# Row-sum reciprocals of an attention and two-MLP kernel sent to their columns through DRAM instead of through TensorE

**Trace summary.** The page is one execution under the profiler, slowest core; times in us unless marked ns, Lnnn a source line. Parts: engine busy times, 40 slices in busy tenths (PEclk is TensorE's granted clock), DMA queues, the critical chain, the costliest instruction groups (busy, mean ns, idle before and its releaser), DMA issues.

```text
span 700.0 us, 12405 instructions
## 1 busy us (share of the span) xinstructions
PE 684.3 (98%) x5056; PEld 672.0 (96%) x5056; DVE 389.2 (56%) x572; ACT 370.8 (53%) x620; POOL 348.9 (50%) x370
## 2 busy tenths in 40 slices
PE   7999999999999999999999999999999999999998
PEld 6988998999999989999999999999999999999997
DVE  4989999999989874342127545203442315545401
ACT  4877887888788884553234333323553324433320
POOL 5787776766777422444334434443444342534440
PEclk9999999999999999999999999999999999999999
DMA  7427426071533121322222232324222231322221
GB/s 172 121 51 169 101 70 162 9 170 37 134 90 81 61 61 46 91 76 90 86 83 63 89 91 77 91 90 143 91 76 90 76 91 46 106 91 78 89 62 67
DMA packets 28920, 62.47 MB, mean 89 GB/s; under 512 B 3776, under 2 KB 4416, under 8 KB 28864
## 3 DMA queue, kind: packets, MB, share of 16 engines
q1 hardware_dynamic: 27344, 58.96, 31.0%
q10 hardware_dynamic: 1520, 2.72, 1.2%
HBM read 59.31 MB, written 2.36 MB: 88 GB/s over the span
## 4 chain that ended last, share of the span: by engine, by line
PE 86%; DVE 6%; POOL 3%; ACT 2%; DMA 1%; issue 1%; SPq 0%; POOLq 0%; DVEq 0%
PE ps L753 20%; PE ps L751 20%; PE ps L750 20%; PE ps L696 8%; PE ps L683 7%; PE ps L673 5%; PE ps L674 5%; DVE prob L495 3%; PE ps L706 1%; POOL kt L289 1%; DVE big_lo L502 1%; DMA q_raw<-in_qT 1%; DVE o_t L525 1%; DMA k_raw<-in_kT 1%; POOL q_sum L271 1%
## 5 line engine op out<-in xcount | busy, mean ns | idle before, releaser
L328 POOL TENSOR_TENSOR w_lo<-k_raw,w_hi 128x512 fp32r<-128x512 f32 x136 | 177.9, 1309 | 269.4 <-ACT w_hi L346 269.1
L750 PE MATMUL ps<-xt_hi,w_hi 128*128 128x288 f32 x640 | 178.3, 293 | 0.7 <-DVE o_t L531 0.7
L751 PE MATMUL ps<-xt_lo,w_hi 128*128 128x288 f32 x640 | 177.9, 294 | 0.0
L753 PE MATMUL ps<-xt_hi,w_lo 128*128 128x288 f32 x640 | 137.0, 295 | 0.0
L346 ACT CAST w_hi<-k_raw 128x512 fp32r<-128x512 f32 x136 | 83.5, 614 | 96.9 <-PE ps L753 93.9
L751 PE MATMUL ps<-big_lo,w_hi 128*128 128x288 f32 x448 | 124.5, 294 | 0.0
L750 PE MATMUL ps<-big_hi,w_hi 128*128 128x288 f32 x448 | 124.3, 292 | 0.0
L750 PEld LDWEIGHTS ps<-xt_hi,w_hi 128*128 128x128 f32 x640 | 120.2, 188 | 0.9 <-issue 0.8
L751 PEld LDWEIGHTS ps<-xt_lo,w_hi 128*128 128x128 f32 x640 | 120.2, 188 | 0.1
L495 DVE TENSOR_SCALAR_CACHE_REDUCE prob<-ps 128x1152 f32<-128x1152 f32 x72 | 97.5, 1354 | 19.8 <-PE ps L674 16.6
L352 ACT CAST big_hi<-ps 128x512 fp32r<-128x512 f32 (+1 forms) x144 | 88.5, 641 | 28.4 <-PE ps L683 26.9
(11 more groups left out here) (69 smaller groups left out, 896.1 us busy)
## 6 DMA issues: line engine op xcount, KB each, us to landing
k_raw<-in_w_stream SPq DMA_DIRECT2D x136, 256.0 KB, 2.5
k_raw<-in_kT SPq DMA_DIRECT2D x31, 288.0 KB, 4.5
q_raw<-in_qT SPq DMA_DIRECT2D x30, 288.0 KB, 5.9
v_raw<-in_v SPq DMA_DIRECT2D x16, 288.0 KB, 6.5
out_x<-prob ACTq DMA_DIRECT2D x8, 288.0 KB, 2.3
q_raw<-in_qT SPq DMA_DIRECT2D x2, 224.0 KB, 5.0
k_raw<-in_kT ACTq DMA_DIRECT2D x1, 288.0 KB, 3.7
q_raw<-in_qT SPq DMA_DIRECT2D x2, 64.0 KB, 3.9
```

The lines of the kernel that those rows point to most:

```text
L328: g.tensor_tensor(w_lo[:, s, :], w_raw[:, s, :], w_hi[:, s, :].bitcast(F32), ALU.subtract).then_inc(w_ready.sem, 1)
L750: mm(dst[:, half], wh, x_h[:, half], start=start, stop=False)
L751: mm(dst[:, half], wh, x_l[:, half], start=False, stop=False)
L753: done = mm(dst[:, half], wl, x_h[:, half], start=False, stop=stop)
```

**Timings so far.**

| | us |
|---|---|
| time, median of 3 runs | 703.15 (699.92 to 703.23) |
| profiled execution, its own time | 702.08 |
| profiled execution, span | 700.0 |
| TensorE busy | 684.3 (98%) |
| VectorE busy | 389.2 (56%) |
| ScalarE busy | 370.8 (53%) |
| GpSimd busy | 348.9 (50%) |
| TensorE busy from 118 to 150 us (32 us of attention) | 31.71 |
| VectorE busy in the same stretch | 29.47 |
| GpSimd busy in the same stretch | 22.98 |

**Computes.**

```python
q_pool = q.reshape(B, H, S // 2, 2, D).mean(axis=3)
scores = scale * np.matmul(q_pool, k.transpose(0, 1, 3, 2))
scores = scores - np.max(scores, axis=-1, keepdims=True)
attn = np.exp(scores)
attn = attn / (np.sum(attn, axis=-1, keepdims=True) + 1e-09)
x = np.matmul(attn, v)            # heads side by side: 512 columns
h = x @ w_in                      # 512 -> 2048
x = softplus(h) @ w_out           # 2048 -> 512
xn = x / rms(x) * rms_g
out = (silu(xn @ w_gate) * (xn @ w_val)) @ w_out2
```

**Modification.** Once a pair's row sums are complete, VectorE takes one over them in one piece of nine columns and transposes that in 32x32 blocks. The synchronising engine stores the blocks to a buffer in DRAM with four DMAs, so that a head's 576 values lie in a row, and loads the rows back with three DMAs, each row to all 64 partitions of its head. GpSimd multiplies the whole 128x576 of the pair with this and, after ScalarE's high part, makes the low part. For pair i the store stands ahead of the loads of pair i + 2 in the queue's order, the loads of the rows between the loads of that pair's two heads, and GpSimd's product ahead of that pair's splitting. The output of the values' product and the row sums get a second buffer. `spread`, `widen` and `normalise` go, as do the 18 matmuls on ones at TensorE's start.

```diff
-SLOT_SPREAD = {2: 0, 4: 1}
-SLOT_WIDEN = 2
-SLOT_X = {3: 0, 5: 1}
+SLOT_X = 6
...
-        row_sum = sb("row_sum", [P, NK])
-        row_inv = sb("row_inv", [P, NT, 2])
+        row_sum = sb("row_sum", [P, 2, NK])
+        row_inv = sb("row_inv", [P, QUAD])
+        row_cols = sb("row_cols", [P, QUAD])
         row_tmp = sb("row_tmp", [P, NK])
-        inv_wide = sb("inv_wide", [P, NT, 2, D])
-        o_t = sb("o_t", [P, Q])
+        inv_rows = nc.dram_tensor("inv_rows", (PAIRS, NK, P), F32).ap()
+        inv_wide = sb("inv_wide", [P, Q])
+        o_t = [sb(f"o_t{i}", [P, Q]) for i in range(2)]
...
+            def store_inverse(i):
+
+                sp.wait_ge(inv_ready.sem, inv_ready.more())
+                for a in range(P // QUAD):
+                    sp.dma_start(inv_rows[i, :, a * QUAD:(a + 1) * QUAD],
+                                 row_cols[a * QUAD:a * QUAD + NK, :]).then_inc(inv_out.sem, 16)
+
+            def spread_inverse(i):
+
+                sp.wait_ge(inv_out.sem, inv_out.more(P // QUAD * 16))
+                if i > 0:
+                    sp.wait_ge(inv_free.sem, inv_free.more())
+                rows = inv_rows[i, :, :].rearrange("k p -> (k p)")
+                for dst, src in ((inv_wide[0:D, :], rows[0:Q]),
+                                 (inv_wide[D:P, FULL * P:Q], rows[Q:Q + TAIL]),
+                                 (inv_wide[D:P, 0:FULL * P], rows[Q + TAIL:2 * Q])):
+                    sp.dma_start(dst, src.partition_broadcast(D)).then_inc(inv_in.sem, 16)
+
             def load_weight(row, n, s):
                 if n >= WR:
                     sp.wait_ge(wraw_free.sem, wraw_free.more())
...
             sp.sem_inc(raw_free.sem, 1)
             for b in range(B):
                 for i in range(H // 2):
+                    if b * NF + i >= 2:
+                        store_inverse(b * NF + i - 2)
                     if b == 0 and i == 0:
                         load_first()
                     else:
                         load_head(b, i * 2, 0)
+                    if b * NF + i >= 2:
+                        spread_inverse(b * NF + i - 2)
                     load_head(b, i * 2 + 1, 1)
+            store_inverse(PAIRS - 2)
+            spread_inverse(PAIRS - 2)
             sp.wait_ge(raw_free.sem, raw_free.more())
             for n in range(B * NW):
+                if n == 2 * WR:
+                    store_inverse(PAIRS - 1)
+                    spread_inverse(PAIRS - 1)
                 load_weight(n % NW, n, n % WR)
 
 
...
                                        vv[:, par, :, 0:D].bitcast(F32), ALU.subtract).then_inc(v_ready.sem, 1)
                 pool.wait_ge(v_done.sem, v_done.more())
 
-            def split_pair(first=False):
-
+            def x_norm(i):
+                pool.wait_ge(folded.sem, folded.more(4))
+                pool.wait_ge(inv_in.sem, inv_in.more(3 * 16))
+                g.tensor_tensor(o_t[i % 2][:, :], o_t[i % 2][:, :], inv_wide[:, :], ALU.mult).then_inc(x_raw.sem, 1)
+
+            def x_lo(i):
+                pool.wait_ge(x_hi_ok.sem, x_hi_ok.more())
+                g.tensor_tensor(xpair(xt_lo, i), o_t[i % 2][:, :], xpair(xt_hi, i).bitcast(F32),
+                                ALU.subtract).then_inc(x_done.sem, 1)
+
+            def split_pair(i):
+
+                first = i == 0
+                if i >= 2:
+                    x_norm(i - 2)
                 if first:
                     pool.wait_ge(kq_free.sem, kq_free.more())
                     k_in[0].more(2 * 16)
                     pool.wait_ge(q0_in.sem, q0_in.more(2 * 16))
                 else:
                     split_k(0)
+                if i >= 2:
+                    x_lo(i - 2)
                 for t0, t1 in ((0, 1), (1, 2), (2, FULL)):
                     split_q(0, slice(t0 * P, t1 * P), slice(t0 * P, t1 * P), last=t1 < FULL)
                     if first and t0 == 0:
...
             pool.sem_inc(kq_free.sem, 2)
             pool.sem_inc(v_free.sem, 2)
             for i in range(PAIRS):
-                split_pair(first=i == 0)
+                split_pair(i)
+            x_norm(PAIRS - 2)
+            x_lo(PAIRS - 2)
             for n in range(B * NW):
                 weight_lo(n % WR)
+                if n == 5:
+                    x_norm(PAIRS - 1)
+                if n == 6:
+                    x_lo(PAIRS - 1)
 
 
         @blk.scalar
...
+            def x_hi(i):
                 act.wait_ge(x_raw.sem, x_raw.more())
-                a.copy(xpair(xt_hi, f)[:, part_cols(part)], o_t[:, part_cols(part)]).then_inc(x_hi_ok.sem, 1)
-
-            def widen():
-                act.wait_ge(inv_raw.sem, inv_raw.more())
-                a.copy(inv_wide[:, :, :, :].rearrange("p t a d -> p (t a) d"),
-                       row_inv[:, :, :].rearrange("p t a -> p (t a)").unsqueeze(2).to_broadcast([P, 2 * NT, D])
-                       ).then_inc(inv_ok.sem, 1)
-
-            def head_pair(prev=None):
+                a.copy(xpair(xt_hi, i), o_t[i % 2][:, :]).then_inc(x_hi_ok.sem, 1)
...
-                    if prev is not None and k in SLOT_SPREAD:
-                        x_hi(prev, SLOT_SPREAD[k])
+                    if i > 0 and k == SLOT_X:
+                        x_hi(i - 1)
...
-            def inverse(par):
-
-                ks = slice(0, SHARED + 1) if par == 0 else slice(SHARED + 1, NK)
-                d.tensor_scalar(row_tmp[:, ks], row_sum[:, ks], 1e-9, None, ALU.add).then_inc(dve_self.sem, 1)
+            def inverse(i):
+
+                d.tensor_scalar(row_tmp[:, :], row_sum[:, i % 2, :], 1e-9, None, ALU.add).then_inc(dve_self.sem, 1)
                 dve.wait_ge(dve_self.sem, dve_self.more())
-                if par == 0:
-                    for other in range(2):
-                        d.reciprocal(row_inv[0:TAIL, FULL, other:other + 1],
-                                     row_tmp[other * TAIL:(other + 1) * TAIL, SHARED:SHARED + 1])
-                first = SHARED + 1 if par else 0
-                d.reciprocal(row_inv[:, 0:FULL, par], row_tmp[:, first:first + FULL]).then_inc(dve_self.sem, 1)
+                d.reciprocal(row_inv[:, 0:NK], row_tmp[:, :]).then_inc(dve_self.sem, 1)
                 dve.wait_ge(dve_self.sem, dve_self.more())
-                if par == 1:
-                    dve.sem_inc(inv_raw.sem, 1)
-
-            def fold(par, part):
+                if i > 0:
+                    dve.wait_ge(inv_apart.sem, inv_apart.more(P // QUAD * 16))
+                d.transpose(row_cols[:, :], row_inv[:, :]).then_inc(inv_ready.sem, 1)
+
...
-            def normalise(part):
-
-                dve.wait_ge(inv_full.sem, inv_full.more())
-                cols = part_cols(part)
-                d.tensor_tensor(o_t[:, cols], o_t[:, cols], ps_part(part), ALU.mult).then_inc(x_raw.sem, 1)
-
-            def x_lo(f, part):
-                dve.wait_ge(x_hi_ok.sem, x_hi_ok.more())
-                cols = part_cols(part)
-                d.tensor_tensor(xpair(xt_lo, f)[:, cols], o_t[:, cols], xpair(xt_hi, f)[:, cols].bitcast(F32),
-                                ALU.subtract).then_inc(x_done.sem, 1)
...
-                    if k == 1 and prev is not None:
-                        inverse(1)
-                    if k in SLOT_SPREAD and prev is not None:
-                        normalise(SLOT_SPREAD[k])
-                    if k == SHARED + 2:
-                        inverse(0)
+                    if k == 1 and i > 0:
+                        inverse(i - 1)
...
-            def spread(part):
-
-                for i, t in enumerate(range(*PARTS[part])):
-                    r = ROWS[t]
-                    inv = inv_wide[0:r, t, :, :].rearrange("p a d -> p (a d)")
-                    done = nc.tensor.transpose(ps_part(part, slice(i * P, i * P + r)), inv, ident[0:r, 0:r])
-                done.then_inc(inv_full.sem, 1)
-
...
-                            if j0 == 0 and par == 0 and not first:
-                                pe.wait_ge(x_done.sem, x_done.more())
-                            if j0 == 0 and par == 1:
+                            if j0 == 0 and (par == 1 or not first):
                                 pe.wait_ge(fold_ok.sem, fold_ok.more())
                             values(par, part, j0, j1)
-                    if k in SLOT_SPREAD and not first:
-                        if SLOT_SPREAD[k] == 0:
-                            pe.wait_ge(inv_ok.sem, inv_ok.more())
-                        pe.wait_ge(fold_ok.sem, fold_ok.more())
-                        spread(SLOT_SPREAD[k])
-
-            pe.wait_ge(const_pe.sem, const_pe.more())
-            keep_warm(WARM_UP)
+
...
+                    pe.wait_ge(x_done.sem, x_done.more(NF))
                     up(0, pair(0), h_full)
                     pe.wait_ge(t_free.sem, t_free.more(len(GROUPS)))
                     pe.wait_ge(fold_ok.sem, fold_ok.more())
                     values(1, 1)
                     pe.wait_ge(w_ready.sem, w_ready.more())
                     up(1, pair(1), h_full)
```

(107 more changed lines are left out.)

**Effect.** Change in run time: +3.8%.

The changed kernel takes 727.88 us (726.57 to 730.32), against 701.53 us for the kernel before in the same comparison: a ratio of 1.0383, with a 95% interval of 1.0354 to 1.0413. The profiled execution has a span of 724.8 us, 24.8 us over that of before.

The account below looks back on a forecast made before the run. It took a GpSimd and load-queue loop of about 34.7 us a pair, against TensorE's 31, as the bound: five turns at about 3.7, 18 us, less 5, plus 0 to 2 for the opening, giving 716 us, range 702 to 725.

Parts of the forecast that it names:

- The direction and the mechanism: Attention: spreading loads behind five head loads delay GpSimd's keys, so this loop becomes the bound; slower was given 0.78.
- The turn of the loop: Attention, per pair: the loop from buffers freed to buffers freed needs about 34.7 us, against TensorE's 31.
- GpSimd's waits that would absorb part of it: Attention, per pair: 2.2 us before the values and about 1.3 before the keys absorb some 3.5 us.
- the 5 us taken off: Taken off 18 us for attention's shorter end, spreads gone from pairs ahead of the loop, and landing earlier than median.
- a first turn: Attention: the loop's first turn uses up the slack; only five more cost about 3.7 us each.
- smaller things: Spreads gone from the pairs ahead of the loop and landing earlier than the median, within the 5 us off.
- the transposes: TensorE in attention: dropping a pair's spreads saves roughly 1 us a pair, some 7 us, if nothing else ends later.
- The opening: TensorE's start: dropping its warm-up matmuls was estimated to cost 0 to 2 us more.
- The other side that was named: Spread lands about 4 us sooner, loop stays under TensorE's period, shed transposes give 697 us; faster had 0.13.

**Why the prediction was right in its cause and wrong in its size.**

**The direction and the mechanism were right.** The prediction said that the spreading loads, queued behind five head loads, would make GpSimd's scaling late, and that this closes a loop which becomes the bound: buffers freed, head loads, spread, scaling, splitting, buffers freed. That is the main cause: with the three spreading loads moved ahead of the head's loads, and nothing else changed, the kernel took 696.5 us instead of 727.9, and GpSimd's 46.5 us of waiting for the landing were gone. With the spread loaded twice in a row it took 750.1 us.

**The turn of the loop came out right, in part by luck.** It was put at 34.7 us and measured 34.9, the mean of five. The sum was a pair of 31 us, plus a delay of 7.2 from the landing, the scaling and the low part, less 3.5 of GpSimd's waits that would absorb part of it. The landing was estimated at 10.5 us after the first head load (from the median landing of the values' load); GpSimd's product started 10.2 us after it on average. Together with the scaling and the low part, 1.4 us each with 1.5 foreseen, the delay was 6.8 us in place of 7.2. At the waits the reading was wrong: the 20.1 us over 9 waits before the values mix the two heads of a pair. In the pair that was read, GpSimd waited 3.6 us before the second head's values, but at 140.3 to 143.9 us, while the next keys were still landing, so that this wait had nothing to absorb. Between the keys at 146.62 and the next first head load at 171.07 the one wait was 2.5 us, before the second head's keys. The two errors nearly cancel: 30.7 + 6.8 - 2.5 is 35.0.

**What failed is the step from the turn to the time: the 5 us taken off, and a first turn and MLPs that cost nothing.** The prediction let the first turn use up the slack for free, charged five more with 3.7 us each, 18 us, and took 5 off for a shorter end of attention and for smaller things. How late TensorE was against the kernel before shows each term. At its first scores of pair 1 it was 0.7 us late. The first turn cost 1.9 more. The next five cost 3.85 each (34.8 us a pair against 31.0), 19.3 in all, about what was said. From there to the fifth softplus of the MLPs 0.9 us came back, with the transposes that TensorE no longer makes there: 0.9, and not 5. And from the fifth softplus to the end 3.9 us were lost again, for which the prediction had no term. That makes the 24.8 us of the two profiled executions, where the prediction's terms make 14.

**The loss in the MLPs stays open.** It lies in parts that the change does not touch: a like run of blocks in the second MLP of batch 0 took 64.5 us (402.67 to 467.16, ScalarE's high parts) against 63.0 (381.07 to 444.05). It shows in all five kernels with the change, whatever became of the loop: from the fifth softplus to the end they took 422.2 to 424.7 us, against 420.1 before. Nothing was tried on it.

**The opening was worth nothing that can be measured.** The prediction gave it 0 to 2 us. Put back into the changed kernel the 18 matmuls gave 727.1 us against 727.9, put back into the kernel with the spreading loads moved ahead 697.1 against 696.5. They do bring the first scores to their later pace, 0.17 us apart in place of 0.32. But with them put back TensorE waited 1.5 us for GpSimd's queries before the scores of the third tile, which started at 14.43 us; without them they started at 14.26. The first scores of pair 1 came at 36.45 us without them and at 36.47 with them put back.

**The other side that was named was the one that the queue's order decides.** The prediction gave 697 us should the spread land about 4 us sooner. That is what moving it ahead brought about, by order instead of speed, at 696.5 us: GpSimd's product then started 2.6 us after the first head load. That the time agrees is partly luck. A pair took TensorE 29.6 us instead of 31.0, by the fifth softplus the kernel was 10.4 us ahead of the one before, where about 7 had been reckoned for the transposes, and 4.5 of these went again in the MLPs.

The queue's behaviour is stated in the Trainium skill, in DMA: Bandwidth & Descriptors, section Queues, rings and completion order: each issuing sequencer owns one row of rings, and on an engine descriptors are consumed in ring order. The trace agrees as far as it goes: the two larger of the three spreading loads, of 144 and 128 KB, took 5.3 and 5.7 us from issue to landing behind 1.4 MB of head loads, and 2.6 and 2.9 ahead of them, where GpSimd never waited for them.

**What to carry to other kernels.**

In this kernel a small load behind large ones cost their time as well as its own (5.7 us to landing against 2.6), and it was the order of issue that decided it: when an added load's data are ready before the buffers of the large ones come free, issue it first. Where a consumer's wait leads back, through the buffers that it frees, to the issue of the same loads, the cost is paid each turn: add up the whole turn, count only those waits that lie on it, and hold it against the pace of the engine that bounds the kernel before, from that engine's own rows. The intervals of the loads can drift against it: here they were 30.1 us on average over five pairs, and TensorE's 31.0. Then follow the delay to the end of the kernel before taking anything off. An addition to an engine that is half idle can become the bound in this way, with the engine's busy share hardly changed (GpSimd: 50% before, 51% after).

**What was not expected of the hardware.**

The granted clock fell to half (0.50) in attention, from 103 to 106 and from 137 to 142 us, after TensorE had been kept waiting (1.83 us ahead of the transposes at 101.54, for one); matmuls of 320 columns then started 0.27 us apart, against 0.15 at full clock. It cost nothing that could be seen, because TensorE was not the bound: in turns with such a dip and without, GpSimd took 24.6 or 24.7 us from its product to the next head load. With the opening matmuls put back the dip came elsewhere, between 65 and 75 us, and the kernel took the same time. The Trainium skill, in TensorE: Matmul & The Clock Gate, part 1, says that the gate passes either all or half of the pulses, 2.4 or 1.2 GHz; the trace agrees, with 0.50 in the dips and 1.00 between them.
